# Attention and two feed-forward layers on one core: q and k handed over by tile with the head's dimension first

**Profiler page.** One profiled execution on the slowest core, in us unless ns is written; L12 is line 12 of the kernel. 1 busy time (PEld: TensorE's weight loads), 2 busy tenths in 40 slices (PEclk: granted clock), 3 DMA queues, 4 the chain that ended last, 5 costly groups with the idle time before them and its releaser, 6 DMA issues.

```text
span 1895.2 us, 28987 instructions
## 1 busy us (share of the span) xinstructions
PE 1879.2 (99%) x10603; PEld 1690.5 (89%) x10603; DVE 1059.2 (56%) x1766; ACT 795.2 (42%) x1442; POOL 1213.0 (64%) x1228
## 2 busy tenths in 40 slices
PE   9999999999999999999999999999999999999999
PEld 8888888888888998888888888899888888888898
DVE  5556864555556665555555555656555555555555
ACT  6553334333334453333333334544333333333442
POOL 4655667666665966666666667696666666666683
PEclk9999999999999999999999999999999999999999
DMA  9652222222222222222222222323122222222210
GB/s 201 155 131 73 78 67 78 67 67 68 67 67 89 79 73 95 67 67 67 67 67 67 67 67 68 100 76 103 56 67 67 67 67 67 67 67 67 78 45 34
DMA packets 159644, 146.59 MB, mean 77 GB/s; under 512 B 60944, under 2 KB 130064, under 8 KB 159248
## 3 DMA queue, kind: packets, MB, share of 16 engines
q1 hardware_dynamic: 159504, 144.74, 25.7%
HBM read 136.86 MB, written 7.86 MB: 76 GB/s over the span
## 4 chain that ended last, share of the span: by engine, by line
PE 95%; DVE 2%; issue 1%; POOL 1%; DMA 0%; ACT 0%; SPq 0%; DVEq 0%; ACTq 0%; POOLq 0%
PE banks L1119 16%; PE banks L1120 15%; PE banks L1121 15%; PE banks L1141 15%; PE banks L1143 15%; PE banks L1142 15%; PE banks L1052 1%; PE banks L1032 1%; PE banks L1075 1%; PE banks L1067 1%; DMA rows_k<-in_k 0%; PE banks L1039 0%; PE banks L1157 0%; DVE m_sb L909 0%; DVE t_sum L845 0%
## 5 line engine op out<-in xcount | busy, mean ns | idle before, releaser
L938 DVE SCALAR_TENSOR_TENSOR acc<-banks,prob,acc 128x512 f32<-128x512 f32 x507 | 380.4, 751 | 509.2 <-PE banks L1143 508.8
L1119 PE MATMUL banks<-xc,w1c 128*128 128x384 f32 x1594 | 538.3, 338 | 0.3
L1120 PE MATMUL banks<-xc,w1c 128*128 128x384 f32 x1594 | 536.8, 337 | 0.0
L1121 PE MATMUL banks<-xc,w1c 128*128 128x384 f32 x1594 | 535.7, 336 | 0.0
L639 POOL TENSOR_TENSOR w1c<-w_sum,w1c 128x512 fp32r<-128x512 f32 x246 | 315.3, 1303 | 300.1 <-ACT w1c L702 300.0
L1141 PE MATMUL banks<-w2c,h_sb 128*128 128x512 f32 x1260 | 496.9, 394 | 3.3 <-POOL w2c L645 1.5
L1143 PE MATMUL banks<-w2c,h_sb 128*128 128x512 f32 x1260 | 497.4, 395 | 0.0
L1142 PE MATMUL banks<-w2c,h_sb 128*128 128x512 f32 x1260 | 496.4, 394 | 0.0
L752 ACT ACTIVATE h_sb<-banks 128x384 fp32r<-128x384 f32 x384 | 188.3, 492 | 609.8 <-DVE banks L870 213.3
L645 POOL TENSOR_TENSOR w2c<-raw,w2c 128x512 fp32r<-128x512 f32 x210 | 268.9, 1302 | 273.3 <-ACT w2c L708 273.3
L1119 PEld LDWEIGHTS banks<-xc,w1c 128*128 128x128 f32 x1594 | 299.3, 188 | 34.0 <-DVE banks L876 3.4
(11 more groups left out here) (102 smaller groups left out, 1710.1 us busy)
## 6 DMA issues: line engine op xcount, KB each, us to landing
raw<-in_moe_w SPq DMA_DIRECT2D x219, 512.0 KB, 4.2
raw<-in_moe_w_out SPq DMA_DIRECT2D x9, 512.0 KB, 4.9
out<-acc SPq DMA_DIRECT2D x18, 256.0 KB, 4.6
rows_q<-in_q SPq DMA_DIRECT2D x16, 256.0 KB, 4.9
rows_k<-in_k SPq DMA_DIRECT2D x16, 256.0 KB, 5.2
rows_v<-in_v SPq DMA_DIRECT2D x16, 256.0 KB, 4.6
x_dram<-x_ring SPq DMA_DIRECT2D x12, 256.0 KB, 3.1
xr<-x_dram SPq DMA_DIRECT2D x2, 1536.0 KB, 7.3
```

What stands on the lines that cost most here:

```text
L938: ins = nc.vector.scalar_tensor_tensor(row, y, prob[:, m, e:e + 1], row, ALU.mult, ALU.add)
L1119: nc.tensor.matmul(dst, w_hi, xs[:, kt, HI, :], start=opens and kt == 0, stop=False, skip_group_check=True)
L1120: nc.tensor.matmul(dst, w_hi, xs[:, kt, LO, :], start=False, stop=False, skip_group_check=True)
L1121: last = nc.tensor.matmul(dst, w_lo, xs[:, kt, HI, :], start=False, stop=kt == 1, skip_group_check=True)
```

**Starting point.**

| what | before |
|---|---|
| median of 3 runs (lowest to highest) | 1896.77 us (1896.56 to 1897.56) |
| the profiled execution's own time | 1896.94 us |
| its span in the profile | 1895.2 us |
| TensorE matmul busy, share of the span | 1879.2 us, 99% |
| VectorE busy | 1059.2 us, 56% |
| ScalarE busy | 795.2 us, 42% |
| GpSimd busy | 1213.0 us, 64% |
| DMA packets, of them under 512 bytes | 159644, 60944 |

**Reference program.**

```python
# q, k, v: (4 batches, 8 heads, 576 positions, 64), attention inside blocks of 64 positions
scores = (q_c @ k_c.transpose(...)) / 8
attn = exp(scores - max); attn /= attn.sum(-1) + 1e-9
x = (attn @ v_c)                        # as (2304 tokens, 512)
P = exp(x @ w_gate - max)               # (2304, 8), then 8 rounds of row and column sums
y = sum over e of P[:, e] * (relu(x @ w1[e]) @ w2[e])      # w1: 512 x 1024, w2: 1024 x 512
out = max(y @ m_w1, y @ m_w2, y @ m_w3) @ m_wout           # 512 x 768, 768 x 512
```

**Modification.** The host hands q and k over as 18 tiles with the head's dimension first (two heads on 128 partitions, tokens along the row), and v as 18 tiles with tokens first, each tile 2 KB to a partition. The kernel loads q and k straight into the operands of the scores, in rings of five tiles in place of rings of three raw and two turned tiles; v keeps its ring of four. The turns of q and k, their evictions and all filler matmuls leave the lists; the rest of the order is the same.

```diff
-    WARM = 9
+    AHEAD = 5
...
-        rows_q, _, end = place("rows_q", [P, 3, H, Dh], F32, acc1_at)
-        rows_k, _, end = place("rows_k", [P, 3, H, Dh], F32, end)
+        q_t, _, end = place("q_t", [P, AHEAD, SCOLS], F32, acc1_at)
+        k_t, _, end = place("k_t", [P, AHEAD, SCOLS], F32, end)
...
-        turns = [x for x in order[:order.index(("m", 0, 1))] if x[0] in "qkt"]
-        helped = {x: (4, 0, 1)[i % 3] for i, x in enumerate(turns)}
+        turns = [x[1] for x in order[:order.index(("m", 0, 1))] if x[0] == "t"]
+        helped = {m: (4, 0, 1)[i % 3] for i, m in enumerate(turns)}
...
+            def load_turned(name, m):
+                src, rows, sems = {"q": (q, q_t, q_landed), "k": (k, k_t, k_landed)}[name]
+                if m >= AHEAD:
+                    sp.wait_ge(scores_done, m - AHEAD + 1)
+                sp.dma_start(rows[:, m % AHEAD, :], src[m].rearrange("p h n -> p (h n)")).then_inc(sems[m % AHEAD], DMA)
...
-            def evict_q(m):
-                act.wait_ge(qt_done, m + 1)
-                nc.scalar.activation(q_t[:, m % 2, :], banks[:, turn_bank("q", m), :], ACT.Copy).then_inc(q_ready, 1)
...
-            def keep_warm(times):
-                for _ in range(times):
-                    nc.tensor.matmul(banks[:, 3, 0:P], ones[:, :], ones[:, :], start=True, stop=True)
...
-            def transpose_rows(rows, m, bank, done):
-                for hp in range(HP):
-                    src = rows[:, m % 3, 2 * hp:2 * hp + 2, :].rearrange("p a d -> p (a d)")
-                    last = nc.tensor.transpose(banks[:, bank, hp * P:(hp + 1) * P], src, ident[:, :])
-                last.then_inc(done, 1)
...
             def scores(m):
-                pe.wait_ge(q_ready, m + 1)
-                pe.wait_ge(k_ready, m + 1)
+                pe.wait_ge(q_landed[m % AHEAD], landed(m, AHEAD))
+                pe.wait_ge(k_landed[m % AHEAD], landed(m, AHEAD))
...
-            pe.wait_ge(consts_ready, 1)
-            keep_warm(WARM)
             pe.wait_ge(consts_ready, 3)
...
+    def by_tile(a):
+
+        return a.transpose(0, 2, 1, 3).reshape(NT, P, H, Dh)
+
+    def dimension_first(a):
+
+        return by_tile(a).reshape(NT, P, H // 2, 2 * Dh).transpose(0, 3, 2, 1)
```

More of the change, by code:

```diff
@@ L21, in build @@
 def build(nc, q, k, v, w_gate, w1, w2, m_w1, m_w2, m_w3, m_wout, out):
-    B, H, S, Dh = q.shape
     N, D = out.shape
@@ L37, in build @@
     DOWNS = UPS_E + QUARTS2
-    HP = H // 2
+    H, Dh, HP = 8, BLOCK, 4
     SCOLS = HP * P
@@ L41, in build @@
     PIECE = 1024
-    WARM = 9
-    assert (Dh, KT, HP, B, NB, TPB, QUARTS, QUARTS2) == (64, 4, 4, 4, 3, 6, 4, 3)
-    assert S % BLOCK == 0 and P == 2 * BLOCK and N == NB * TOK
+    AHEAD = 5
+    assert (q.shape, v.shape) == ((NT, P, HP, P), (NT, P, H, Dh)) and (KT, NB, TPB, QUARTS, QUARTS2) == (4, 3, 6, 4, 3)
+    assert P == 2 * BLOCK and N == NB * TOK
     PLACE = {1: 0, 2: 1, 4: 2, 5: 3, 6: 4, 7: 5, 3: 6}
@@ L91, in build @@
         xc1, xc1_at, late_end = place("xc_other", [P, 2, 2, CHUNK], F32R, end)
-        rows_q, _, end = place("rows_q", [P, 3, H, Dh], F32, acc1_at)
-        rows_k, _, end = place("rows_k", [P, 3, H, Dh], F32, end)
+        q_t, _, end = place("q_t", [P, AHEAD, SCOLS], F32, acc1_at)
+        k_t, _, end = place("k_t", [P, AHEAD, SCOLS], F32, end)
         rows_v, _, end = place("rows_v", [P, 4, H, Dh], F32, end)
         probs, _, end = place("probs", [P, 3, SCOLS], F32, end)
-        q_t, _, end = place("q_t", [P, 2, SCOLS], F32, end)
-        k_t, _, end = place("k_t", [P, 2, SCOLS], F32, end)
         probs_t, _, end = place("probs_t", [P, 2, SCOLS], F32, end)
@@ L116, in build @@
         consts_ready = sem("consts_ready")
-        q_landed, k_landed = ([sem(f"{n}_landed{i}") for i in range(3)] for n in "qk")
+        q_landed, k_landed = ([sem(f"{n}_landed{i}") for i in range(AHEAD)] for n in "qk")
         v_landed = [sem(f"v_landed{i}") for i in range(4)]
-        qt_done, kt_done, q_ready, k_ready = sem("qt_done"), sem("kt_done"), sem("q_ready"), sem("k_ready")
         scores_done, max_ready, shifted, exp_done = sem("scores_done"), sem("max_ready"), sem("shifted"), sem("exp_done")
@@ L145, in build @@
         block = ctx.enter_context(nc.Block())
-        q_v, k_v, v_v = (t.rearrange("b h s d -> b s h d") for t in (q, k, v))
         w1_v = w1.rearrange("e (k p) (g f) -> e g p k f", p=P, f=GF)
@@ L274, in build @@
         FIRST = """
[L275 to L298, removed]
+            lg0 lq0 lk0 s0 lq1 lk1 lq2 e0 n0 s1 lk2 lk3 load1.0 lv0 lq3 s2 t0 e1 lk4 e2 lq4 lv1 v0 n1 lq5 n2 w1a.0 s3 lv2 t1 e3 n3
@@ new lines, in build @@
+            t2 lk5 g0 lq6 lk6 v1 s4 g1 lq7 w1s.0 e4 n4 v2 lv3 hA2 s5 lk7 g2 lA2 hA1 t3 lq8 e5 s6 tT30 v3 t4 lv4 lA1 tT10 n5 lk8 e6
+            lv5 tT20 n6 s7 hT20 tT11 hT10 lk9 lq9 load2.0 g3 v4 lk10 hA0 tT21 t5 tT40 hT11 h221 lq10 g4 lA0 v5 tT12 tT32 lT11 tT31
+            hT12 lv6 m0.1 w2.0 m0.2 hT40 g5 lT10 lT20 lq11 lk11 tT22 lT12 hT21 l221 tT42 hT22 lT22 hT32 lq12 s8 t6 lv7 hT42 tT41
+            lT21 lT40 lT42 h222 e7 hT41 h220 c0.11 m0.5 l220 hT30 hT31 load1.1 lk12 l222 lq13 n7 m0.6 s9 lv8 v6 m0.3 t7 lT41 c0.12
@@ new lines, in build @@
+            lT32 s10 lT30 load1.2 lT31 lo0.11 lo0.12 g6 v7 m0.7 w1a.1 c0.22 g7 w1s.1 m0.4 lo0.22 c0.21 e8 lv9 lk13 lo0.21 d0.3 n8
+            e9 lk14 lv10 n9 m1.1 d0.4 m1.5 t8 lv11 m1.2 v8 c1.11 d0.5 m1.6 lo1.11 d0.0 m1.3 w1a.2 c1.12 load2.1 m1.7 lv12 t9 w1s.2
+            c1.22 s11 e10 d0.1 lq14 load1.3 w2.1 lq15 lo1.12 m1.4 d0.2 lo1.22 c1.21 lo1.21 g8 v9 s12 m2.1 lq16 e11 m2.5 load1.4
+            m2.2 w1a.3 load2.2 c2.11 n10 m2.6 lq17 m2.3 c2.12 n11 d1.3 m2.7 lo2.11 c2.22 d1.4 w1s.3 lv13 t10 g9 s13 w2.2 d1.5 lk15
@@ new lines, in build @@
+            lv14 m2.4 v10 lk16 e12 load2.3 c2.21 lo2.12 lk17 d1.0 lo2.22 n12 lo2.21 g10 t11 d1.1 lv15 w1a.4 s14 v11 d1.2 t12 e13
+            s15 g11 n13 e14 v12 n14 m3.1 e15 m3.5 m3.2 c3.11 m3.6 t13 m3.3 s16 w2.3 g12 v13 lo3.11 t14 n15 load2.4 d2.3 e16 g13
+            c3.12 v14 lv16 d2.4 lv17 s17 t15 m3.7 g14 v15 load1.5 n16 e17 d2.5 g15 t16 n17 w1s.4 c3.22 d2.0 v16 lo3.12 m3.4 c3.21
+            t17 lo3.22 d2.1 g16 lo3.21 v17 d2.2 g17 load2.5 load1.6 m4.1 gmax0 d3.3 m4.5 d3.4 gmax1 w1a.5 w1s.5 m4.2 m4.6 d3.5
@@ new lines, in build @@
+            m4.3 c4.11 c4.12 d3.0 m4.7 w2.4 lo4.11 gmax2 c4.22 lo4.12 d3.1 m4.4 c4.21 gmax3 lo4.22 lo4.21 load1.7 load2.6 gmax4
+            d3.2 w1a.6 m5.1 rows0 w1s.6 colsd0 m5.5 d4.3 cols0 m5.2 m5.6 c5.11 lo5.11 d4.4 m5.3 w2.5 load1.8 load2.7 d4.5 load1.9
+            c5.12 m5.7 c5.22 lo5.12 d4.0 w1a.7 m5.4 lo5.22 c5.21 lo5.21 d4.1 d4.2 rows1 colsd1 m6.1 d5.3 d5.4 rows2 m6.5 cols1
+            m6.2 m6.6 c6.11 d5.5 m6.3 colsd2 w2.6 lo6.11 cols2 d5.0 m6.7 c6.12 c6.22 lo6.12 rows3 load1.10 w1s.7 w1a.8 lo6.22 d5.1
@@ new lines, in build @@
+            m6.4 d5.2 cols3 m7.1 d6.3 load2.8 w1s.8 m7.5 colsd3 d6.4 m7.2 m7.6 c6.21 c7.11 rows4 m7.3 m7.7 lo6.21 load1.11 lo7.11
+            w2.7 c7.12 c7.22 w1a.9 cols4 lo7.12 lo7.22 d6.5 d6.0 colsd4 m7.4 rows5 colsd5 c7.21 m8.1 w2.8 m8.5 d6.1 cols5 d6.2
+            m8.2 lo7.21 c8.11 rows6 d7.3 m8.6 d7.4 lo8.11 load2.9 m8.3 w1s.9 c8.12 colsd6 m8.7 c8.22 cols6 rows7 d7.5 d7.0 w1a.10
+            lo8.12 colsd7 lo8.22 m8.4 scale0 m9.1 w1s.10 cols7 d7.1 scale1 scale2 c8.21 m9.5 lo8.21 m9.2 load2.10 scale3 load1.12
@@ L299, in build @@
+            c9.11 scale4 m9.6 m9.3 load2.11 d7.2 c9.12 scale5 d8.3 lo9.11 m9.7 c9.22 merge3 lo9.12 d8.4 d8.5 m9.4 lo9.22 d8.0
+            c9.21 d8.1 lo9.21 w2.9 d8.2 merge4
         """
@@ L325, in entry @@
             kind = next(k for k in ("load1", "load2", "xload", "w1a", "w1s", "w2", "lq", "lk", "lv", "lg", "mlo", "lo", "gmax", "rows", "colsd",
-                                    "cols", "scale", "merge", "turn", *"qktsenvgxmcd") if word.startswith(k))
+                                    "cols", "scale", "merge", "turn", *"tsenvgmcd") if word.startswith(k))
             numbers = word[len(kind):].lstrip(".").split(".")
@@ L364, in build @@
         order += [("d", LAST_N, t) for t in TILES]
-        work = [x for x in order if x[0] != "x"]
-        assert len(work) == len(set(work))
+        assert len(order) == len(set(order))
         def numbered(stages):
@@ L444, in turned_tile, with turn_bank @@
             return banks[:, bank, :].rearrange("p (k n) -> p k n", n=P)
-        turns = [x for x in order[:order.index(("m", 0, 1))] if x[0] in "qkt"]
-        helped = {x: (4, 0, 1)[i % 3] for i, x in enumerate(turns)}
-        def turn_bank(name, n):
-            return helped.get((name, n), 4)
+        turns = [x[1] for x in order[:order.index(("m", 0, 1))] if x[0] == "t"]
+        helped = {m: (4, 0, 1)[i % 3] for i, m in enumerate(turns)}
+        def turn_bank(m):
+            return helped.get(m, 4)
         paired = max(x[1] for x in order[:order.index(("m", 0, 5))] if x[0] == "s") + 1
@@ L459, in build @@
         logits = banks[:, 6, HP * BLOCK:HP * BLOCK + NT * E]
```

(61 more changed lines are left out.)

**Estimate beforehand.** TensorE was taken to set the time almost everywhere; 8 us from the first stretch and about 8 from 15 later turns, 16 less 3, took 1896.8 to about 1883 us, range 1875 to 1890.

**After the run.** New time over old: 0.9945, so faster.

The changed kernel takes 1886.96 us, median of 5 runs (1883.86 to 1887.99), against 1896.77 us (5 runs, 1896.56 to 1897.56); the ratio is 0.9945 with a 95% interval of 0.9934 to 0.9956. The forecast was 1883 us, 1875 to 1890, so the time lies inside the range, 4 us above the likeliest value. The profiled execution took 1887.33 us, with a span of 1885.4 us.

The account below looks back on a forecast made before the run.

Parts of the forecast that it names:

- The 15 turns between dense products: Behind the product begun at 48.96 us: 15 turns at 0.63 us, 9.4 us, of which overlap leaves about 8 us.
- busy records: On TensorE: the 36 turns of q and k take 22.6 us of recorded busy time, 0.63 us a turn.
- The first stretch: Up to the product begun at 48.96 us: 21 turns and all fillers go, softmax chain limits the gain, 8 us.
- a little earlier: First scores start a little earlier, as the first k tile needs no turn and eviction after landing at 6.20 us.
- perhaps 85%: In the first stretch VectorE, 62 to 75% full, can close up to perhaps 85%.
- the ninth tile's shift: The product begun at 48.96 us waits until VectorE has shifted scores begun at 44.97 us, however empty TensorE is.
- new waits: Deduction of 3 us from the 16 us, for new waits and a granted clock that may fall without fillers.
- 54 fillers: Fillers that leave TensorE in the first stretch, 9.1 us of busy time in the records.
- The way to a slower kernel that was named: TensorE at 1.2 GHz through the first stretch and into dense products, ending near 1905 us; slower given 0.04.
- The transfers: In the first stretch, transfers at full share move rows of 2 KB in place of 256 bytes; no separate size.

**Why the prediction was right, and which terms were off.**

**Main cause.** The kernel became faster because TensorE, which sets its time, no longer makes the 36 turns of q and k. With fillers and the new loads kept and the turns and their evictions taken out, the time fell from 1896.69 to 1884.46 us, 12.2 us. The rings, deeper in the second of these, were not tested alone. The new loads alone changed nothing (1896.69 us, ratio 0.9997, 0.9987 to 1.0006). The changed kernel, without fillers, measured 1886.96 and, in a second set, 1884.85 us; before was 1896.77 to 1897.86.

**The 15 turns between dense products were forecast at 8 us, and gave 6.5.** From the product m0.5 to the small matmul for the gate's maximum, which stands behind all attention work, the kernel before took 108.9 us; the four profiled executions without turns whose clock was whole there took 102.3 to 102.6. That is 0.43 us a turn, not the 0.63 us of the busy records (22.6 us for 36): about a third of a record is overlap with its neighbours. The forecast allowed for overlap, but too little (8 us is 0.53 a turn). The kernel before shows it already: a turn there starts at 57.61 us with a record of 0.66 us, and the product behind it at 58.02, 0.41 us later. In the first profiled execution of the changed kernel 1.4 us of this went to the clock, since m0.5 and the product behind it ran at half rate; hence 5.0 us there.

**The first stretch was forecast at 8 us, and gives between 0 and 7.4, by the clock.** With the old fillers in place and the clock at 1.00 but for parts of 10 to 30 us, m0.5 began at 41.54 us in place of 48.96: 7.4 us. Of these, 1.3 came with the new loads alone in the one execution profiled (47.68 us). The first scores began at 5.45 us in place of 7.64, since the first k tile's turn and eviction are gone: 2.2 us, more than "a little earlier". The reasoning behind the 8 held: VectorE, forecast to close up to perhaps 85%, did so to 80% from the first scores to m0.5 (29.0 of 36.1 us; before 28.7 of 41.3) and was full for a stretch (9.83 of 10.20 us from 24.0 to 34.2), and no kernel had its first large product before 34.2 us, whatever the fillers. That m0.5 waits for the ninth tile's shift was right too: with the wait shortened by a tile it began straight after the turn before it, at 39.88 us. (The wait is the program's and not the bank's: the bank of m0.5 is the eighth tile's.) But that bound is not alone, since the next product then waited 1.72 us for VectorE's low parts and ended about where it does with the old fillers and the whole wait (its last matmul starts at 43.84 and 43.68 us). Without fillers, m0.5 came at 44.43 us in one profiled execution and at 48.84 in another.

**The step that was too small: 3 us for "new waits" and a clock that may fall.** The clock fell in every execution of the changed kernel (means of 0.993 to 0.998); the new waits were not measured apart and lie within the two terms above. In one execution TensorE ran at 0.51 from 13.7 to 27.3 us, full for 12.93 of the 13.6 us, while VectorE, with 3.83 us of work from 20 to 30, waited for scores. Two things follow from its half speed: scores come late, and the first dense products run at half rate. Against the execution with the old fillers, the first large product, m0.1, was 2.9 us later (37.12 and 34.23) and the gate's matmul 4.3 us later (148.39 and 144.11); by the span the difference was 2.9 us, as the filled kernel lost 1.4 us behind the gate, 0.8 of it in one wait for VectorE. The executions of the changed kernel range from 1883.40 us at a mean clock of 0.998 to 1890.33 at 0.993, and three with fillers and a clock of 1.000 took 1882.6 to 1883.8. So the 16 us forecast ahead of deductions were 6.5 + 7.4, about 14, and the clock takes 0 to 7 of them, not a fixed share of 3. The range held because these misses, 2 us there and about 1 more in the clock at the median, stayed small against its width of 15 us; no term of the sum saw how far single executions spread. The "54 fillers" of the forecast are records, two to a filler; the list has 27, and no term used the count.

**The way to a slower kernel that was named** (half clock through the front and into the dense products, 1905 us) does occur in its first half. It went furthest in the execution of 1890.33 us, where m0.5 came at 48.84 us; but from 50 us on the clock was at 1.00, and the 6.5 us behind m0.5 were not lost.

**The transfers** were named as a help to the front, being at full share. They were relieved (208 GB/s at a share of 0.98 before, 257 at 0.77 with the new loads and the turns kept) and that bought 0.4 us in the median, within the noise. In the kernel before TensorE waited 0.9 us for these transfers in the first 300 us: here a full DMA share was no bound.

**What stays open:** how much the fillers are worth in the median. The changed kernel's ten executions centre on 1886.5 us, with fillers it was 1884.46 and 1883.63, but in the one set in which both ran the medians were 1884.85 and 1883.63 and the intervals overlap. That the lower clock lengthens single executions is shown, by products at half rate and a softmax that waits for scores; the size of the mean effect, 1 to 3 us by these medians, is not settled. Why the clock falls in one execution at about 13.9 us and in another of the same program at about 17.7 is open too.

**What to carry to other kernels.**

Work that comes off the engine which sets the time is worth its issue time between neighbours, which is less than its record (0.43 of 0.63 us here), and here it brought that in full only where the engine was dense on both sides. In a sparse stretch the same removal lets the next chain bind (VectorE here) and may lower TensorE's clock, so look at the granted clock there and quote a range by execution; fillers that look like waste can be what keeps the spread small. And a wait that is taken away is worth little if the next piece of work is held by something that ends no earlier than before.

**What the runs showed of the hardware that was not expected.**

The clock listed for the first stretch does not tell its rate. The first 32 scores of the changed kernel are listed at 1.00; the chain of waits has this line for them (start, length, work):

```profile
5.37 1.99 PE banks L1022 x32
```

```profile
10.00:20.00 10.00, 9.24 (x177) 8.36 (x176) 7.80 (x16) 5.86 (x11) 6.47 (x8) 1.00 1.05 386
20.00:30.00 10.00, 8.92 (x165) 8.14 (x165) 6.93 (x12) 5.57 (x10) 8.21 (x8) 0.83 0.88 286
30.00:40.00 10.00, 9.75 (x144) 9.12 (x146) 8.45 (x21) 6.14 (x14) 4.28 (x4) 0.83 0.43 135
```
